# Recurrent attention: the inverse of the decay's product by one reciprocal of all its columns

**Profiler page.** One profiled execution on the slowest core, in us unless ns is written; L12 is line 12 of the kernel. 1 busy time (PEld: TensorE's weight loads), 2 busy tenths in 40 slices (PEclk: granted clock), 3 DMA queues, 4 the chain that ended last, 5 costly groups with the idle time before them and its releaser, 6 DMA issues.

```text
span 777.1 us, 16194 instructions
## 1 busy us (share of the span) xinstructions
PE 718.4 (92%) x6320; PEld 666.5 (86%) x6320; DVE 473.5 (61%) x1181; ACT 297.5 (38%) x773; POOL 167.7 (22%) x240
## 2 busy tenths in 40 slices
PE   6669897999999898999999989899999998989998
PEld 5559787998999887899989978899989997879998
DVE  6866875367564687447575487635665568854322
ACT  1124785221112488421211368622211148842211
POOL 6965594100000014300000002411000000431000
PEclk9999999999999999999999999899999999989999
DMA  9995000032543200003635400000533030000000
GB/s 142 169 298 125 2 1 1 1 62 43 89 56 66 79 1 2 2 1 62 83 63 78 107 0 2 1 1 22 82 49 56 9 95 0 3 1 1 22 21 21
DMA packets 120138, 37.23 MB, mean 48 GB/s; under 512 B 114896, under 2 KB 115680, under 8 KB 120064
## 3 DMA queue, kind: packets, MB, share of 16 engines
q1 hardware_dynamic: 116320, 26.36, 21.8%
q0 software_dynamic: 3744, 9.85, 4.2%
HBM read 25.17 MB, written 4.72 MB: 38 GB/s over the span
## 4 chain that ended last, share of the span: by engine, by line
PE 70%; DVE 11%; issue 5%; ACT 5%; POOL 3%; POOLq 0%; ACTq 0%; DVEq 0%
PE psum L1110 20%; PE psum L1124 19%; PE psum L1012 6%; PE psum L1015 3%; PE psum L1049 3%; PE psum L1085 3%; PE psum L951 3%; DVE x_all L713 2%; PE psum L967 2%; PE psum L1065 2%; PE psum L931 2%; ACT x_all L592 2%; DVE qk L713 1%; DVE xn L865 1%; PE psum L1094 1%
## 5 line engine op out<-in xcount | busy, mean ns | idle before, releaser
L1110 PE MATMUL psum<-qk,w 128*128 128x256 f32 x1296 | 184.5, 286 | 0.0
L1124 PE MATMUL psum<-w,qk 128*128 128x384 f32 x864 | 179.2, 344 | 2.8 <-ACT share L592 2.3
L1110 PEld LDWEIGHTS psum<-qk,w 128*128 128x128 f32 x1296 | 168.2, 188 | 3.1 <-issue 1.2
L1124 PEld LDWEIGHTS psum<-w,qk 128*128 128x128 f32 x864 | 145.1, 188 | 7.3 <-DVE qk L878 3.1
L878 DVE SCALAR_TENSOR_TENSOR qk<-psum,qk 128x256 fp32r<-128x256 f32 x144 | 60.7, 422 | 146.4 <-ACT qk L677 146.0
L677 ACT ACTIVATE qk<-psum 128x256 fp32r<-128x256 f32 x144 | 55.2, 383 | 228.5 <-PE psum L1110 228.5
L713 DVE TENSOR_TENSOR x_all<-psum,x_all 128x512 fp32r<-128x512 f32 (+3 forms) x152 | 75.4, 510 | 29.2 <-ACT x_all L592 27.6
L592 ACT ACTIVATE x_all<-psum 128x512 fp32r<-128x512 f32 (+3 forms) x152 | 65.8, 455 | 42.7 <-PE psum L979 25.8
L713 DVE TENSOR_TENSOR qk<-psum,qk 64x384 fp32r<-64x384 f32 (+1 forms) x88 | 48.9, 556 | 38.3 <-ACT qk L592 37.3
L1065 PE MATMUL psum<-x_all,vh 128*128 128x256 f32 (+1 forms) x384 | 67.8, 300 | 3.9 <-ACT share L592 3.8
L637 ACT ACTIVATE px<-psum,nm 128x640 f32<-128x640 f32 (+2 forms) x96 | 61.0, 635 | 20.2 <-DVE nm L832 18.9
(11 more groups left out here) (123 smaller groups left out, 985.4 us busy)
## 6 DMA issues: line engine op xcount, KB each, us to landing
q_swap<-qk SPq DMA_DIRECT2D x32, 192.0 KB, 3.5
ld<-in_alpha_dram SPq DMA_DIRECT2D x24, 192.0 KB, 3.2
ld<-in_q_dram SPq DMA_DIRECT2D x24, 192.0 KB, 4.0
ld<-in_k_dram SPq DMA_DIRECT2D x24, 192.0 KB, 4.6
w_in<-in_moe_w_ch_dram POOLq DMA_DIRECT2D x6, 768.0 KB, 10.4
out_dram<-x_wide POOLq DMA_DIRECT2D x18, 192.0 KB, 2.3
ldv<-in_v_dram SPq DMA_DIRECT2D x24, 96.0 KB, 4.2
ldv<-in_v_dram SPq DMA_DIRECT2D x24, 64.0 KB, 3.6
```

Source lines behind the costliest of these rows:

```text
L1110: ins = mm(bank(B_UP[m % 2], MT), w1[:, wa, kt, f * P:(f + 1) * P], xnt[:, xa, kt, c0:c0 + MT], start=kt == 0 and wa == xa == HI, stop=kt ...
L1124: ins = mm(bank(B_ACC[t], DM), hid(m)[:, ha, t * P:(t + 1) * P], w2[:, wa, f, :], start=f == 0 and ha == wa == HI, stop=f == FT - 1 and wa ...
```

**Timings so far.**

| | before |
|---|---|
| median of 3 runs | 781.68 us |
| profiled execution, its own time | 778.73 us |
| its span | 777.1 us |
| TensorE matmul, busy | 718.4 us (92%) |
| VectorE, busy | 473.5 us (61%) |
| ScalarE, busy | 297.5 us (38%) |
| VectorE busy in 0 to 57 us (batch 0's recurrence, and the weights' load) | 41.80 us |
| VectorE busy in 200 to 245.5 us (a woven stretch) | 27.80 us |
| TensorE matmul busy in 200 to 245 us | 44.82 us of 45.00 |
| mean granted TensorE clock, share of full speed | 0.987 |

**Task.**

```python
state = alpha[:, :, t, :, None] * state + np.einsum('bhd,bhe->bhde', k[:, :, t], v[:, :, t])
y[:, :, t] = np.einsum('bhd,bhde->bhe', q[:, :, t], state)
...                                    # for t in range(S); alpha is 0.8 to 1
x = _moe_ref(x=x, **moe_kwargs)        # x = y as [batch, 768, 384]
return _moe2_ref(x=x, **moe2_kwargs)   # x + relu(norm(x) @ w_ch1) @ w_ch2
```

**Change tried.** The reciprocal of the last column and the four backward scans that start from it are replaced by one reciprocal of all 4 x 128 columns of `prod`. The semaphore `end_done` goes with them.

```diff
@@ -722,14 +722,8 @@
                     ins = vec.tensor_tensor_scan(prod[:, n, :], quad(banks["alpha"])[:, n, :], zeros, 1.0,
                                                  ALU.mult, ALU.add)
                 ins.then_inc(s["prod_done"], 1)
-
                 dve.wait_ge(s["prod_done"], b * NC + c + 1)
-                vec.reciprocal(inv[:, :, P - 1], prod[:, :, P - 1]).then_inc(s["end_done"], 1)
-                dve.wait_ge(s["end_done"], b * NC + c + 1)
-                for n in range(NP):
-                    ins = vec.tensor_tensor_scan(inv[:, n, P - 2::-1], quad(banks["alpha"])[:, n, P - 1:0:-1],
-                                                 zeros[:, 0:P - 1], inv[:, n, P - 1:P], ALU.mult, ALU.add)
-                ins.then_inc(s["scan_done"], 1)
+                vec.reciprocal(inv[:, :, :], prod[:, :, :]).then_inc(s["scan_done"], 1)
```

More of the change, by code:

```diff
@@ L329, in build_program @@
         names = """la0 la1 ld0 ld1 q_swapped ldv0 ldv1 ldv2 w1_in w2_in g_in out_dma out_last x1_free pads_set consts_set raw_q raw_k raw_v raw_gate raw_o raw_scaled raw_hi raw_split
-            w_scaled w_hi w_split aT_done qT_done kT_done prod_done scan_done end_done end_kept kq_done knT_done kn_done sc_done sc_masked
+            w_scaled w_hi w_split aT_done qT_done kT_done prod_done scan_done end_kept kq_done knT_done kn_done sc_done sc_masked
             upd_done state_sum state_done y_done xt_hi xt_lo
```

**Estimate beforehand.** TensorE was taken to bound the woven stretches, with VectorE the busiest engine in the opening. Opening +6 and woven stretches +10 us on 781.7 gave 797 us, range 774 to 814.

**Outcome.** Run time went up by 1.9%.

The kernel with the change takes 795.59 us (median of 4 runs, 795.42 to 798.58) against 781.50 (779.97 to 783.45, 4 runs) for the kernel before: ratio 1.0188, 95% interval 1.0155 to 1.0221. It is slower by 14 us. The profiled execution has a span of 793.9 us against 777.1.

What follows compares the result with a forecast made beforehand.

Steps and rivals of the forecast that it cites:

- the opening: Where batch 0's recurrence runs alone: six chunks, +8.7 us, some 3 absorbed by VectorE's present waits, so +6 us.
- the woven stretches: 18 chunks with the next batch's recurrence inside a batch's MLP: 3.5 us a batch, +10 us for three.
- The duration of the 512 columns: The wide reciprocal on VectorE: by estimate 2.4 to 4.5 us, taken as 3.3, 1.45 us more per chunk.
- a fixed start-up: Reciprocals of 4 and 6 columns take the same 180 ns; if the excess is start-up, 512 columns take about 0.8 us.
- The share that comes through in the woven stretches: Per batch, one chunk on the chain pays 1.45 us, the others about 0.4 each: 3.5 us a batch.
- the margin of 1.4 us: Woven chunks: state's sum (220.18 to 220.59) to the transposes needing it (222.03), so about 0.4 us comes through.
- The first part: Woven stretches: the one chunk per batch whose scans are on the chain of waits pays 1.45 us.
- The 0.4: Woven chunks off the chain: about 0.4 us each comes through past the 1.4 us margin.
- only 3 of 8.7 us be absorbed: Opening: of +8.7 us over six chunks, some 3 are absorbed by VectorE's present waits, leaving +6.
- The reading that VectorE is the busiest engine there: Opening, batch 0's recurrence alone: VectorE is the busiest engine, with a late chunk's backward scans on the chain.
- The other side: If 512 columns take about 0.8 us, each chunk gains 1 us and the kernel ends at 775 us; faster given 0.25.

**Why the prediction was right, and where its terms were wrong.**

The forecast was 797 us (774 to 814), slower; the kernel took 795.59, against 781.50 before. The sign, the size and the cause hold. The forecast was a sum of two terms: the opening, where batch 0's recurrence runs alone, and the woven stretches, where the recurrence of the next batch runs inside a batch's MLP. The main cause of the loss is VectorE's time: a reciprocal of 512 columns takes 3.353 us where the small reciprocal and the four scans took 1.85, and VectorE, working in program order, makes the MLP's and the state's short operations behind it late for TensorE. Shown: with the scans and the inverse left where they were and only a 1.6 us reciprocal, unread by anyone, put behind them, the kernel took 795.08 us, against 779.49 for the kernel before beside it.

- **The duration of the 512 columns, taken as 3.3 us from estimates of 2.4 to 4.5 us, was right.** It was the middle of two readings of very short reciprocals, and that was partly luck. The measured sizes are 553 ns for 64 columns, 1603 for 236 and 3353 for 512: (3353 - 553) / 448 = 6.25 ns a column, on a start of some 153 ns. By that line 4 columns take 178 ns (182 measured), but 6 take 191 (180 measured). Columns costing 6 ns do not show reliably between instructions of 4 and 6 columns, so the equal 180 ns of the two was no sign of a fixed start-up.
- **The share that comes through in the woven stretches was set too low: 3.5 us a batch, against 5.35.** The forecast let one chunk of a batch, whose scans were on the chain of waits, pay 1.45 us, and five others 0.4 each, from the margin of 1.4 us that one of them had between VectorE's sum of the state and TensorE's transposes that need it. The first part was right: behind those scans stands the MLP's closing addition, and TensorE waited 1.4 us more for it. The 0.4 came out right by luck: 1.45 less 1.4 is 0.05, so by its own numbers the sum is 1.7 us a batch, 5 in three, and the forecast 793. Measured are four waits for the state's sum, 0.82, 0.34, 0.20 and 0.34 us, 1.7 together. The 0.20 is where the margin had been read; in the kernel before the three others had only 0.65 to 0.80 us. Missing was the first chunk of each batch: its q and k are already in place, so the scaling follows the inverse at once and TensorE's transposes of the keys waited 1.2 us. Missing too was a loss after each wait: the transposes of q and k stand in the chain with 1.06 us after a wait and with 0.87 without one. Four times 0.19 us and the same for the keys (0.66 against 0.44) is 1.0 us. Together 1.4 + 1.7 + 1.2 + 1.0 = 5.3 us; TensorE's idle time in the stretch grew by 4.36 us and its busy time by 1.05.
- **The opening was set too high: +6 us forecast, +2.55 in the two profiles, and with the change in the woven chunks alone the kernel still took 795.03 us.** The step that failed was to let only 3 of 8.7 us be absorbed. In the kernel before TensorE waited 9.0 us in the opening for alpha and k from memory; with the change 1.7 us, and 6.3 us for the wide reciprocal (0.2 for the scans before). VectorE's longer work filled time in which the loads were awaited. How much of the opening's cost remains is open, as equal openings start the projection up to 3.3 us apart. The reading that VectorE is the busiest engine there was off, too: in the first 57 us GpSimd has 44.4 us by the profile, VectorE 41.8.
- **The two errors went against each other**: the opening 3.4 us too high, the woven stretches 6 us too low (10 forecast, 16.06 measured). So the sum of 16 us came out nearer the measured one (14.1 us between the medians, 16.8 between the profiled spans) than its terms deserve. The second difference is the larger one since the execution profiled before, 778.73 us, was quicker than the median.
- **The other side, 775 us if 512 columns took 0.8 us, would not have come about either.** With the reciprocal cut to 0.55 us a chunk (64 columns, the keys scaled by the product instead) the kernel took 779.94 us, against 779.49 before: the stretches with a recurrence got only 0.4 us shorter, since TensorE hardly waited for VectorE there, and in the opening it waited 11.0 us for loads.
- That the inverse is ready later does not explain it: with the scans kept and the keys scaled by a copy made 1.04 us later on GpSimd, the kernel took 780.95 us, against 779.49, and each woven stretch 0.3 us more. That delay was two thirds of the change's.

**What to carry to other kernels.**

Fewer instructions are not less time: price an operation per column before putting one wide instruction for five narrow ones, and do not extrapolate from widths of a few columns, where the start hides the slope. On an engine at 60% that works in program order, a longer instruction is paid for by the unrelated short ones behind it: list what stands behind it, and the slack of each against the matmuls that need it. Slack makes the price one-sided, so that the same microsecond can cost much when added and give back almost nothing when removed.

**What the runs showed of the hardware.**

VectorE's reciprocal of f32 costs 6.25 ns a column on average (553 ns for 64 columns and 3353 for 512, 128 partitions; 6.1 up to 236 columns, 6.3 beyond), while a multiplication of 512 columns (k by the inverse) takes 0.68 us and a scan of 127 columns 0.46. So the serial recurrence of four scans, 1.60 us, is twice as fast as an elementwise reciprocal of as many columns. The Trainium skill gives VectorE 0.96 GHz ("Trainium Kernel Development and Optimization", section "NeuronCore Architecture") and a repeat count of 8 for the divide ("VectorE: DVE Perf Modes", section "First, the fixed hardware budget"). By an estimate from that clock the measured 6.25 ns are 6 cycles a column, so here the repeat count is not the number of cycles per column.

GpSimd's addition of 512 columns took 1041 ns with a broadcast second operand, less than the 1.4 us expected from its 735 to 775 ns for 256 columns of two full operands.
